# Two buffers for queries and keys, and the normalising of two units of each head on ScalarE in the first batch

### Which function is being tuned?

```python
# q, k, v: (4, 8, 576, 64), f: (4, 8, 576), all fp32
scores = scale * np.matmul(q, k.transpose(0, 1, 3, 2))
cum = np.cumsum(np.log(np.clip(f, 0.0001, 1.0)), axis=-1)
decay = cum[:, :, :, None] - cum[:, :, None, :]
scores = np.where(causal, -1000000000.0, scores + decay)
scores = scores - np.max(scores, axis=-1, keepdims=True)
attn = np.exp(scores)
attn = attn / (np.sum(attn, axis=-1, keepdims=True) + 1e-09)
attn_out = np.matmul(attn, v)          # then 2304 tokens x 512
...
g = x @ w_gate                          # 512 x 1536
x = (g * (1.0 / (1.0 + np.exp(-g))) * (x @ w_val)) @ w_out
...
out += P[:, e:e + 1] * (np.maximum(x @ w1[e], 0.0) @ w2[e])   # e in 0..7
```

### What was edited?

`qk_split` and `qk_raw` get two buffers, used by the parity of the head; the room comes from the second buffer of the running sums (`neg_cum_rows1`), which moves elsewhere in the on-chip memory. Queries and keys are loaded two heads ahead. The second head's transfer is issued right behind the first head's running sums. In the first batch the split of the next head moves from item S3 to item S1. In the first batch ACT instead of DVE multiplies units 2 and 3 by the reciprocal of the row sum (`norm_alone`), and PE waits for a semaphore of its own there. The edits that only allocate are cut.

```diff
+        QKS, QKRAW = [], []
+        for i in range(2):
+            QKS.append(at(f"qk_split{i}", o, [PARTS, 3, SEQ], F32R)); o += 12 * SEQ
+            QKRAW.append(at(f"qk_raw{i}", o, [PARTS, 2, SEQ], F32)); o += 8 * SEQ
         assert o <= O_H
...
+        o += 8 * GF * GC
+        NCB[1] = at("neg_cum_rows1", o, [PARTS, SEQ], F32); o += 4 * SEQ
+        assert BASE + o <= 229344
 
...
 
+        def split_at(i, j):
+
+            return 1 if alone_scores(i, j) else 3
+
+        def normed(i, j, u):
+
+            if alone_scores(i, j):
+                return 2 * j + min(u + 1, 2)
+            return heads(i, j, NU, u + 1) - 2 * NH
+
         def score_at(i, j, t):
...
@@ -533,11 +546,11 @@
 
             def load_qk(i, j):
 
-                need(sp, s_klo, heads(i, j, 1, 0))
-                need(sp, s_qlo, heads(i, j, 1, 0))
+                need(sp, s_klo, heads(i, j, 1, -1))
+                need(sp, s_qlo, heads(i, j, 1, -1))
                 for half in range(2):
-                    sp.dma_start(QKRAW[HD * half:HD * half + HD, :, :], qk[bass.ds(heads(i, j, 1, 0), 1)].rearrange(
-                        "a d t s -> d (a t) s")).then_inc(s_qk, 16)
+                    sp.dma_start(QKRAW[j % 2][HD * half:HD * half + HD, :, :], qk[bass.ds(heads(i, j, 1, 0), 1)]
+                                 .rearrange("a d t s -> d (a t) s")).then_inc(s_qk[j % 2], 16)
 
             def load_v(i, j):
                 h = heads(i, j, 1, 0)
@@ -581,6 +594,7 @@
             sp.dma_start(nck_dram, FG[:]).then_inc(s_nckd, 16)
             sp.wait_ge(s_nckd, 16)
             load_cum(-1, 0)
+            load_qk(-1, 1)
             load_cum(-1, 1)
 
             def work(i, lag, kind, a, b):
@@ -595,8 +609,8 @@
                         sp.wait_ge(s_cqt, 1)
                         load_gv(1)
                 if (kind, b) == ("S", 0):
-                    if head_exists(i, a + 1):
-                        load_qk(i, a + 1)
+                    if head_exists(i, a + 2):
+                        load_qk(i, a + 2)
                     if head_exists(i, a + 2):
                         load_cum(i, a + 2)
                 if (kind, b) == ("T", 2) and head_exists(i, a + 1):
@@ -684,7 +698,8 @@
 
             def q_lo(i, j):
                 pool.wait_ge(s_qkhi, heads(i, j, 1, 1))
-                pool.tensor_tensor(QKS[:, 2, :], QKRAW[:, 0, :], QKS[:, 0, :].bitcast(F32), ALU.subtract)\
+                split, raw = QKS[j % 2], QKRAW[j % 2]
+                pool.tensor_tensor(split[:, 2, :], raw[:, 0, :], split[:, 0, :].bitcast(F32), ALU.subtract)\
                     .then_inc(s_qlo, 1)
 
             def g_lo(i, g, piece):
@@ -731,7 +746,7 @@
                 if kind == "S" and head_exists(i, a + 1) and behind(i, lag, "decay"):
                     decay(i, a + 1, b)
 
-                if (kind, b) == ("S", 3) and head_exists(i, a + 1) and behind(i, lag, "q_lo"):
+                if (kind, b) == ("S", split_at(i, a)) and head_exists(i, a + 1) and behind(i, lag, "q_lo"):
                     q_lo(i, a + 1)
                 if (kind, b) == ("T", 0) and behind(i, lag, "v_lo"):
                     pool.wait_ge(s_vhi, heads(i, a, 1, 1))
@@ -792,6 +807,14 @@
                                           accum_out=PSUMS[0:r, par, t:t + 1])
                 last.then_inc(s_exp, 1)
 
+            def norm_alone(i, j, u):
+
+                par, t = j % 2, UNITS[u][0]
+                r = ROWS[t]
+                p = PRB[0:r, POS[t]:POS[t] + KEYS[t]]
+                act.wait_ge(s_rec, heads(i, j, NU, u + 1))
+                act.activation(p, p, ACT.Copy, scale=PREC[0:r, par, t:t + 1]).then_inc(s_norma, 1)
+
             def turned_hi(i, j, u):
 
                 act.wait_ge(s_pt, heads(i, j, NU, u + 1))
@@ -800,9 +823,9 @@
                 last.then_inc(s_pth, 1)
 
             def qk_hi(i, j):
-                act.wait_ge(s_qk, heads(i, j, 32, 32))
-                need(act, s_score, heads(i, j, NU, 0))
-                act.activation(QKS[:, 0:2, :], QKRAW[:], ACT.Copy).then_inc(s_qkhi, 1)
+                act.wait_ge(s_qk[j % 2], heads(i, j - j % 2, 16, 32))
+                need(act, s_score, heads(i, j, NU, -NU))
+                act.activation(QKS[j % 2][:, 0:2, :], QKRAW[j % 2][:], ACT.Copy).then_inc(s_qkhi, 1)
 
             def v_hi(i, j):
                 act.wait_ge(s_v, heads(i, j, 32, 32))
@@ -871,6 +894,8 @@
             def work(i, lag, kind, a, b):
                 if kind == "S" and behind(i, lag, "exp"):
                     exps(i, a, b)
+                if kind == "S" and b > 1 and alone_scores(i, a) and lag == 3:
+                    norm_alone(i, a, b)
                 if kind == "T" and behind(i, lag, "turned_hi"):
                     turned_hi(i, a, b)
                 if kind == "P" and behind(i, lag, "x_hi"):
@@ -879,7 +904,7 @@
                     act.wait_ge(s_gp, steps(i, a, GF, b + 1))
                     act.activation(SIG[:, b, :], bank(RING + 2 * b, GC), ACT.Sigmoid).then_inc(s_sig, 1)
 
-                if (kind, b) == ("S", 3) and head_exists(i, a + 1) and behind(i, lag, "qk_hi"):
+                if (kind, b) == ("S", split_at(i, a)) and head_exists(i, a + 1) and behind(i, lag, "qk_hi"):
                     qk_hi(i, a + 1)
                 if (kind, b) == ("T", 0) and behind(i, lag, "v_hi"):
                     v_hi(i, a)
@@ -1009,6 +1034,8 @@
                     .then_inc(s_den, 1)
                 dve.wait_ge(s_den, heads(i, j, NU, u + 1))
                 dve.reciprocal(PREC[0:r, par, t:t + k], PDEN[0:r, par, t:t + k]).then_inc(s_rec, 1)
+                if alone_scores(i, j) and u > 1:
+                    return
                 dve.wait_ge(s_rec, heads(i, j, NU, u + 1))
                 for t in UNITS[u]:
                     r = ROWS[t]
@@ -1025,8 +1052,8 @@
             def k_lo(i, j):
 
                 dve.wait_ge(s_qkhi, heads(i, j, 1, 1))
-                k = QKS[HD:PARTS, 1, :]
-                dve.tensor_tensor(k, QKRAW[HD:PARTS, 1, :], k.bitcast(F32), ALU.subtract).then_inc(s_klo, 1)
+                k = QKS[j % 2][HD:PARTS, 1, :]
+                dve.tensor_tensor(k, QKRAW[j % 2][HD:PARTS, 1, :], k.bitcast(F32), ALU.subtract).then_inc(s_klo, 1)
 
             def x_lo(i, j, k):
                 dve.wait_ge(s_xh, heads(i, j, 2, k + 1))
@@ -1055,7 +1082,7 @@
 
                 if kind == "S" and behind(i, lag, "norm"):
                     norm(i, a, b)
-                if (kind, b) == ("S", 3) and head_exists(i, a + 1) and behind(i, lag, "k_lo"):
+                if (kind, b) == ("S", split_at(i, a)) and head_exists(i, a + 1) and behind(i, lag, "k_lo"):
                     k_lo(i, a + 1)
                 if kind == "G" and behind(i, lag, "silu"):
 
@@ -1326,15 +1353,19 @@
                     r, off, a = ROWS[t], score_at(i, j, t), 0
                     while a < KEYS[t]:
                         n = min(512 - (off + a) % 512, KEYS[t] - a)
-                        k = QKS[:, 1, a:a + n]
+                        split = QKS[j % 2]
+                        k = split[:, 1, a:a + n]
                         last = three(PS[0:r, off + a:off + a + n],
-                                     [(QKS[:, w, PARTS * t:PARTS * t + r], k) for w in (0, 2)], True, True)
+                                     [(split[:, w, PARTS * t:PARTS * t + r], k) for w in (0, 2)], True, True)
                         a += n
                 last.then_inc(s_score, 1)
 
             def turn(i, j, u):
 
-                pe.wait_ge(s_norm, heads(i, j, NU, u + 1))
+                if alone_scores(i, j) and u > 1:
+                    pe.wait_ge(s_norma, 2 * j + u - 1)
+                else:
+                    pe.wait_ge(s_norm, normed(i, j, u))
 
                 need(pe, s_ptl, heads(i, j, NU, u - 1))
                 if u < 2 and not first_batch(i):
```

More of the change, by code:

```diff
@@ L230, in build @@
         PTL = at("probs_t_lo", o, [PARTS, PT_LEN], F32R); o += 4 * PT_LEN
-        NCB[1] = at("neg_cum_rows1", o, [PARTS, SEQ], F32); o += 4 * SEQ
         VH = at("v_hi", o, [PARTS, NT, 3 * HD], F32R); o += 12 * NT * HD
         VL = at("v_lo", o, [PARTS, NT, 3 * HD], F32R); o += 12 * NT * HD
-        QKS = at("qk_split", o, [PARTS, 3, SEQ], F32R); o += 12 * SEQ
-        QKRAW = at("qk_raw", o, [PARTS, 2, SEQ], F32); o += 8 * SEQ
+        QKS, QKRAW = [], []
+        for i in range(2):
+            QKS.append(at(f"qk_split{i}", o, [PARTS, 3, SEQ], F32R)); o += 12 * SEQ
+            QKRAW.append(at(f"qk_raw{i}", o, [PARTS, 2, SEQ], F32)); o += 8 * SEQ
         assert o <= O_H
@@ L308, in build @@
         HR = at("gated_raw", o + 4 * GF * GC, [PARTS, GF, GC], F32)
-        assert BASE + o + 8 * GF * GC <= 229344
+        o += 8 * GF * GC
+        NCB[1] = at("neg_cum_rows1", o, [PARTS, SEQ], F32); o += 4 * SEQ
+        assert BASE + o <= 229344
         PS = ctx.enter_context(nc.psum_tensor("psum", [PARTS, 8 * 512], F32))
@@ L333, in build @@
```

(4 more changed lines are left out.)

### Where does the old version spend its time?

One profiled execution on the slowest core, in us unless ns is written; L12 is line 12 of the kernel. 1 busy time (PEld: TensorE's weight loads), 2 busy tenths in 40 slices (PEclk: granted clock), 3 DMA queues, 4 the chain that ended last, 5 costly groups with the idle time before them and its releaser, 6 DMA issues.

```text
span 2289.1 us, 34798 instructions
## 1 busy us (share of the span) xinstructions
PE 2214.0 (97%) x12567; PEld 2028.4 (89%) x12567; DVE 1621.9 (71%) x3443; ACT 1046.8 (46%) x1884; POOL 1201.8 (52%) x978
## 2 busy tenths in 40 slices
PE   5699999999999999999999999999999999999999
PEld 5699999999989888888888889898888988888888
DVE  7879889889868577666676666666676666666665
ACT  5667777777633333333343333333343333333332
POOL 6756656656446234544456544544556445445443
PEclk8899999999999999999999999999999999999999
DMA  4333333333321112122122222222221322222222
GB/s 142 91 95 108 110 95 110 108 95 110 94 78 56 38 56 65 61 69 74 59 71 69 89 74 68 62 74 66 64 74 56 102 67 63 74 65 65 74 62 68
DMA packets 142011, 178.58 MB, mean 78 GB/s; under 512 B 10448, under 2 KB 112848, under 8 KB 138768
## 3 DMA queue, kind: packets, MB, share of 16 engines
q1 hardware_dynamic: 141840, 176.36, 25.3%
HBM read 171.53 MB, written 4.79 MB: 77 GB/s over the span
## 4 chain that ended last, share of the span: by engine, by line
PE 79%; DVE 9%; issue 4%; ACT 3%; POOL 3%; DMA 2%; SPq 0%; DVEq 0%; POOLq 0%; ACTq 0%
PE psum L1302 48%; PE psum L1442 28%; PE psum L1370 2%; PE psum L1348 1%; DVE gated_hi L1076 1%; DMA qk_raw<-qk 1%; DVE gated_lo L1079 1%; ACT probs L791 1%; DVE probs_t_lo L1022 1%; POOL w_pieces_lo L702 1%; DVE probs L998 1%; POOL u_lo L707 1%; DVE qk_split L1029 1%; DVE probs L1016 1%; POOL decay L673 1%
## 5 line engine op out<-in xcount | busy, mean ns | idle before, releaser
L702 POOL TENSOR_TENSOR w_pieces_lo<-w_pieces,w_pieces_hi 128x768 fp32r<-128x768 f32 x192 | 406.3, 2138 | 722.6 <-DVE w_pieces L1127 715.0
L1240 DVE SCALAR_TENSOR_TENSOR acc<-psum,route_p,acc 128x512 f32<-128x512 f32 x516 | 385.6, 749 | 239.4 <-PE psum L1302 238.9
L1302 PE MATMUL psum<-u_hi,hidden_lo 128*128 128x512 f32 x1152 | 458.5, 398 | 0.0
L1302 PE MATMUL psum<-u_lo,hidden_hi 128*128 128x512 f32 x1152 | 455.8, 396 | 0.0
L1302 PE MATMUL psum<-u_hi,hidden_hi 128*128 128x512 f32 x1152 | 450.4, 391 | 5.3 <-DVE hidden_lo L1212 4.5
L1442 PE MATMUL psum<-x_pieces_hi,w_pieces_lo 128*128 128x384 f32 x1344 | 450.3, 335 | 0.0
L1442 PE MATMUL psum<-x_pieces_hi,w_pieces_hi 128*128 128x384 f32 x1344 | 450.1, 335 | 0.0
L909 ACT ACTIVATE hidden_hi<-z 128x384 fp32r<-128x384 f32 x288 | 148.2, 524 | 420.2 <-POOL z L758 196.1
L835 ACT ACTIVATE w_pieces_hi<-w_pieces 128x768 fp32r<-128x768 f32 x192 | 183.4, 955 | 275.0 <-DMA w_pieces<-w_expert 209.8
L1442 PEld LDWEIGHTS psum<-x_pieces_hi,w_pieces_hi 128*128 128x128 f32 x1344 | 253.5, 189 | 24.3
L1442 PE MATMUL psum<-x_sums_lo,w_pieces_hi 128*128 128x384 f32 x768 | 258.8, 337 | 0.0
(11 more groups left out here) (132 smaller groups left out, 4268.2 us busy)
## 6 DMA issues: line engine op xcount, KB each, us to landing
w_pieces<-w_expert SPq DMA_DIRECT2D x192, 256.0 KB, 3.1
u_raw<-w_expert SPq DMA_DIRECT2D x96, 512.0 KB, 4.7
g_raw<-w_gated SPq DMA_DIRECT2D x24, 1024.0 KB, 5.0
qk_raw<-qk SPq DMA_DIRECT2D x64, 288.0 KB, 4.2
g_raw<-w_gated SPq DMA_DIRECT2D x24, 512.0 KB, 3.5
neg_cum_rows<-neg_cum SPq DMA_DIRECT2D x32, 288.0 KB, 4.6
out<-acc SPq DMA_DIRECT2D x18, 256.0 KB, 3.4
v_raw<-v_main SPq DMA_DIRECT2D x32, 128.0 KB, 2.1
```

Source lines behind the costliest of these rows:

```text
L702: pool.tensor_tensor(WL[n % 2][:, a:b, :], WR[n % 2][:, a:b, :], WH[n % 2][:, a - A22:b - A22, :].bitcast(F32), ALU.subtract).then_inc(s_w ...
L1240: dve.scalar_tensor_tensor(out=acc, in0=y, scalar=p, in1=acc, op0=ALU.mult, op1=ALU.add)\
L1302: last = pe.matmul(out_ap, a, b, start=start and i == 0, stop=stop and i == len(passes) - 1)
```

### What were the times without the change?

| | |
|---|---|
| median of 3 runs | 2289.36 us (2286.0 to 2289.45) |
| the profiled execution | 2290.94 us, span 2289.1 us |
| PE busy, whole span | 2214.0 us (97%) |
| PEld / DVE busy, whole span | 2028.4 us (89%) / 1621.9 us (71%) |
| ACT / POOL busy, whole span | 1046.8 us (46%) / 1201.8 us (52%) |
| PE busy in 0 to 30, 30 to 60, 90 to 120 us | 14.25, 20.44, 22.61 us of 30 |
| granted clock of PE in 0 to 30, 30 to 60, 90 to 120 us | 1.00, 0.77, 0.67 |
| PE busy in 120 to 150 and 300 to 400 us | 29.65 of 30, 97.23 of 100 us |

### What happened to the run time?

About level: a run takes 0.17% less time than it did.

The changed kernel takes 2283.65 us (median of 20 runs, 2280.97 to 2287.12) against 2287.84 us for the kernel before (20 runs, 2284.5 to 2291.25). The ratio is 0.9983 with a 95% interval of 0.9976 to 0.999: faster by 4.2 us, or 0.17%. The profiled execution took 2286.58 us, its span is 2284.8 us. It lies 2.9 us above its median, as that of the kernel before lies 3.1 us above its own, so the two traces differ by about what the medians do.

A forecast was written before the change was run, and what follows sets the result against it. The first batch was taken as bound by the transfer loop, 11.2 us a head, with VectorE close behind. A 10.0 us rhythm saves 1.2 us a head, 9 in all: 2289.4 - 9 = 2280 us, range 2273 to 2287.

The forecast's parts named there:

- faster by over 0.2%: Whole kernel: the outcome given chance 0.74, beside 0.20 for within 0.2% and 0.06 for slower by over 0.2%.
- the case given 0.20: Whole kernel: the time stays within 0.2% of the kernel before; chance 0.20.
- Either half of the change alone would run into the other limit: First batch: transfer loop (11.2 us a head) and VectorE (about 9.8 us) lie close, so one half alone meets the other.
- 1.2 us a head over seven or eight heads: First batch: the rhythm falls from 11.2 to 10.0 us a head, 9 us in all.
- my price of 0.82 us for this pass: First batch, VectorE: normalising two units costs 0.82 + 0.77 = 1.6 us a head, bringing VectorE to about 8.2 us.
- 9.2 us forecast: First batch, ScalarE: two added passes, 1.5 us a head, bring it to 9.2 us.
- the sum: Whole kernel: 1.2 us a head over seven or eight heads, 9 us in all; 2289.4 - 9 = 2280 us.
- The way to the other side: First batch: ScalarE's passes delay exponentials and split of turned probabilities; rhythm 11.5 instead of 11.2 us, time 2292 us.
- Behind the first batch next to nothing: After the first batch: gated matmuls keep TensorE busy 97% of the time, so next to no gain there.

### Why was the prediction right in its direction and range, and twice too high in its gain?

The forecast was 2280 us, a gain of 9 us, with 2273 to 2287 us as the range. Measured were 2283.65 us and a gain of 4.2 us (0.17%, ratio 0.9983, interval 0.9976 to 0.999). The time lies in the range; the chance of 0.74 stood on "faster by over 0.2%", and the change landed in the case given 0.20. That the time lies in the range is in part luck: the range reached to 2287 us, almost the 2287.84 us of no change at all.

**The main cause of the measured time** is that the change takes two nearly equal limits off the loop of the first batch at once, and pays with a slow start. The one limit is the transfer of the next head's queries and keys, about 4.5 us, which could be issued only when the single buffer was free; the other is VectorE's order. Heads 1 to 7 take 76.5 us instead of 83.6 us, 7.1 us less. With the buffers alone they take 81.4 us, with the move to ScalarE alone 80.6 us, so that the halves bring 2.2 and 3.0 us by themselves. Against the 7.1 us, head 1 begins at 26.94 instead of 23.65 us, 3.3 us later. What is left, 3.8 us at the start of the second batch, is the 4.2 us of the time. That the two together bring 1.9 us more than their sum rests on one trace of each kernel and is not shown by the times.

- **"Either half of the change alone would run into the other limit": right in the main.** The buffers alone, which keep the slow start, left the time unchanged (2287.6 us, ratio 1.0002), the move alone brought 3.0 us (2285.13 us, 0.9989).
- **"1.2 us a head over seven or eight heads": the size was about right, both ends of it were not.** I took 11.2 us a head from one head between 60 and 72 us. Over the seven heads the kernel before needed 11.9 us on average, with three heads of 13.15, 12.89 and 12.61 us. In the latter two VectorE's normalising of unit 2 took 1.65 us beside GpSimd's remainder of the queries, and 0.49 us in the other five; my price of 0.82 us for this pass was the mean over the seven. For the changed kernel I took 10.0 us, and it needs 10.9 us. The difference is 1.0 us a head. ScalarE's work was sized well (9.2 us forecast; in 60 to 90 us it is busy 24.41 of 30, 8.9 us in a head of 10.9), but not the waits in its order: for VectorE's row maxima and for turned pieces. That ScalarE stands in the loop was shown, in the kernel with head 1's split put back, by an additional copy of 0.52 us in each of six heads: seven heads went from 76.4 to 81.2 us. Giving one of the two units back to VectorE lengthened them from 76.4 to 78.1 us. With the weights' copy moved to another place of ScalarE's order they took 77.6 us instead of 76.5 us; but GpSimd's remainder of the weights moved with it, and VectorE lost 2.7 us beside GpSimd, so this decides nothing. As far as the runs go there is no single limit behind the 10.9 us any more: more work on either ScalarE or VectorE lengthens the loop.
- **The step that failed is one that the sum didn't have: the start.** The sum multiplied a steady rhythm by the number of heads. The seven heads brought 7.1 of the 9 us forecast, and the start cost 3.3 us. For the change also moves head 1's split ahead of head 0's first exponential, where its transfer can't be hidden. ScalarE waits until 14.13 us for the transfer, splits (1.17 us), loads the exponential's table (1.28 us) and starts the first exponential at 16.61 instead of 13.78 us. With that one split put back behind the first exponentials, head 1 begins at 25.29 us, the second batch 1.68 us earlier, and the kernel takes 2281.69 us (0.9974, interval 0.9966 to 0.9983). So the early split accounts for half of the 3.3 us. Of the other 1.6 us, 0.7 us comes with the move to ScalarE alone (head 1 at 24.32 us); in 0.8 us the first exponential is late because GpSimd gets the running sums later, probably beside the early transfer, which no run tested.
- **The way to the other side** (that ScalarE's two new passes delay its exponentials and its split of the turned probabilities, so that the loop grows to 11.5 us) is real as a mechanism: TensorE's longest sum of waits between 20 and 115 us is now for ScalarE's normalising, 12.8 us. Its price of 11.5 us a head did not come: the seven heads needed 10.9 us each.
- **"Behind the first batch next to nothing": right.** From 300 to 500 us TensorE is busy 194.22 us against 194.02 us, and its waits for others between 115 and 560 us are the same to 0.1 us a row.

The Trainium skill (Perfetto Trace Analysis, Tensor Engine Instruction (MATMUL, LD_WEIGHTS)) says that ScalarE, VectorE and GpSimd take their instructions strictly first in, first out. The traces agree: the table load, which waits for nothing and ran at 7.91 us before, did not pass the split that waited for its transfer, and ran at 15.32 us.

### What carries over to other kernels?

A second buffer and a shifted pass each help little while the other limit stands close behind; look for the pair, and measure both halves. When work is moved earlier in an engine's order, go through the first round by itself: there the input is not yet prefetched, and everything behind it in the order, one-time loads included, waits with it. Take the cost of a loop from all its rounds, not from one of them, and the price of an instruction from each of its executions: a mean can be that of two quite different times. When work is moved on one engine, see what its neighbour now runs beside.

### What did the runs show of the hardware that I had not expected?

VectorE's instructions can be drawn out beside one of GpSimd. Both engines in the kernel before, by time, in heads 2 and 3:

```profile
43.68 1.41 POOL L687 TENSOR_TENSOR qk_split<-qk_raw,qk_split 128x576 fp32r<-128x576 f32 x1
...
43.72 1.65 DVE L1016 TENSOR_SCALAR probs<-probs,prob_rec 128x512 f32<-128x512 f32 x1
...
56.23 0.48 DVE L1016 TENSOR_SCALAR probs<-probs,prob_rec 128x512 f32<-128x512 f32 x1
...
56.84 1.41 POOL L687 TENSOR_TENSOR qk_split<-qk_raw,qk_split 128x576 fp32r<-128x576 f32 x1
```

In head 2 VectorE's pass begins 0.04 us behind GpSimd's remainder of the queries and takes 1.65 us; in head 3 it comes first and takes 0.48 us. Head 6 is like head 2 (1.65 us, at 90.21 us); both passes end 0.28 us after GpSimd's instruction. In the same two heads the remainder of the keys took 1.39 instead of 0.76 us, beside GpSimd's remainder of the weights. With the two buffers alone, where GpSimd's remainder of the queries comes two items earlier, the pass takes 0.49 us in all seven heads. With the weights' copy and its remainder moved back, GpSimd's instruction lies over one of VectorE of 128x2, which then took 0.80 instead of 0.16 us and ended 0.02 us behind it. That VectorE waits for GpSimd in these places is read from such coincidences. The same passes on ScalarE, slower than VectorE's undisturbed 0.49 and 0.53 us, took 0.71 and 0.77 us on average wherever GpSimd was.

Neighbouring heads run the same ScalarE instructions at two paces. The changed kernel, ScalarE's instructions by time, in the head from 48 us and in the next:

```profile
55.36 0.71 ACT L816 ACTIVATE probs<-probs,prob_rec 128x512 f32<-128x512 f32 x1
55.98 0.42 ACT L839 ACTIVATE xh<-psum 64x320 fp32r<-64x320 f32 x1
...
66.80 0.70 ACT L816 ACTIVATE probs<-probs,prob_rec 128x512 f32<-128x512 f32 x1
67.52 0.43 ACT L839 ACTIVATE xh<-psum 64x320 fp32r<-64x320 f32 x1
```

In the first head an instruction begins 0.09 us before the one ahead of it has ended; in the second this holds for two steps, and at the other three it begins 0.02 us after. From unit 2's to unit 3's normalising the same five steps take 2.18 us there and 2.58 us here, and these heads are 10.8 and 11.9 us long, so that 0.4 of the 1.1 us lies here. The Trainium skill (ScalarE: Activation LUTs, What ACT_TABLE_LOAD costs) says that activations back to back overlap by about 93 ns; the trace agrees for the first head and for two of the five steps of the second. Why the overlap is lost there stays open.

The last thing is TensorE's clock at the end of the first batch, where the gated matmuls set in without a gap. Busy us by engine, granted clock, DMA; the kernel before, the changed one, and the one with the first split late:

```profile
112.00:116.00 4.00, 4.00 (x16) 3.45 (x15) 0.88 (x2) 0.43 (x1) 0.68 (x2) 0.50 0.01 3
116.00:120.00 4.00, 3.96 (x17) 3.78 (x17) 2.40 (x9) 2.12 (x4) 0.99 (x2) 0.50 0.01 2
```

```profile
112.00:116.00 4.00, 3.96 (x17) 3.62 (x16) 2.55 (x9) 2.07 (x3) 0.98 (x2) 0.50 0.00 0
116.00:120.00 4.00, 4.00 (x30) 4.00 (x29) 1.53 (x4) 1.55 (x7) 0.88 (x1) 0.92 0.02 4
```

```profile
112.00:116.00 4.00, 4.00 (x33) 4.00 (x32) 2.24 (x7) 3.50 (x8) 1.64 (x3) 1.00 0.02 4
```

The granted clock is 0.50, the lower of the two levels (1.2 GHz), until about 120 us in the kernel before and about 116 us in the changed one, while TensorE is busy all the time; where the first split is late it is at 1.00 from 112 us on. From head 8's start to the scores of its last unit (115.54, 119.49 and 123.51 us) that kernel needs 13.8 us, the changed one 16.1 and the kernel before 16.3 us. Part of the difference between these single executions is therefore the moment at which the clock rises, which no experiment here controlled. (The whole trace with the first split late is 10.2 us shorter than that of the kernel before, 2278.9 against 2289.1 us, where the medians differ by 6.4 us.) That is why the causes above are read from the heads in front of it and from the medians.
